# Larger MLP tiles, a token-major second layer, streamed weights, and attention and Fourier steps placed between the MLP's chunks

### What is the reference?

```python
scores = scale * np.matmul(q, k.transpose(0, 1, 3, 2))
mask_local = (rel >= 0) & (rel < 32)                       # heads 0 to 3
mask_strided = (rel >= 0) & (pos[None, :] % 32 == pos[:, None] % 32)   # heads 4 to 7
attn = softmax(np.where(masks, scores, -1e9))              # max taken off, sum + 1e-9
x = (attn @ v), heads side by side                         # (4, 576, 512)

h = x.transpose(0, 2, 1) @ U @ V                           # U (576, 32), V (32, 576)
u = x + h.transpose(0, 2, 1)
x2 = u + np.maximum(u @ w_ch1, 0.0) @ w_ch2                # (512, 2048), (2048, 512)

mixed = np.real(np.fft.fft(np.fft.fft(x2, axis=1), axis=2))
u2 = x2 + mixed
un = (u2 - mean) / np.sqrt(var + 1e-6)
out = u2 + np.maximum(un @ w2_ch1, 0.0) @ w2_ch2
```

### What was edited?

The kernel becomes one sequence of 192 slots, 96 to an MLP, without hardware loops. An MLP has six tiles of 384 tokens that cross batch borders, and still 16 chunks. The first layer is as before but 384 columns wide. The second layer is token-major: a 128x128 block of hidden values is stationary and 512 columns of weights stream past it, in three blocks of 128 tokens, so that the sums come out as rows of tokens and no transposes of them are needed. The residual of the first MLP is built from the tokens in DRAM and from one or two more matmuls per 128 tokens in a tile's first chunk. First-layer weights stream through a ring of four chunks and are loaded and split again for every tile (12 times 4 MB in place of twice); second-layer weights stay for the whole MLP and are replaced during the last tile of the first MLP.

Attention of batch 0 runs alone, in 14 pipelined steps. A step of batches 1 to 3 is put into each of 14 slots of tiles 0, 1 and 2. The Fourier stage and the layer norm are put, 15 slots a batch, from slots 48, 64, 98 and 114 on. Attention products become plain float32 matmuls, with the mask added by VectorE rather than by a matmul; tokens, the sums of the first MLP and the input of the second go through DRAM. Queries, keys and values are loaded by step, not by batch. GpSimd splits second-layer weights, ScalarE and VectorE the first-layer ones.

```diff
+TILE = 384
+TILES = BATCH * SEQ // TILE
+SUBS = TILE // P
+SLOTS = TILES * FT
+RING1 = 4
+A_SLOTS = 14
+D_START = (3 * FT, 4 * FT, 6 * FT + 2, 7 * FT + 2)
+D_SLOTS = 15
...
+def attention_at(g):
+    b, t = 1 + g // FT, g % FT
+    return (b, t) if b < BATCH and t < A_SLOTS else None
+def dft_at(g):
+    for b in range(BATCH):
+        if D_START[b] <= g < D_START[b] + D_SLOTS:
+            return b, g - D_START[b]
+    return None
...
+            def load_w1(h):
+                m, f = h // SLOTS, h % FT
+                if h >= RING1:
+                    sp.wait_ge(s_hid, h - RING1 + 1)
+                src = (w1_0, w1_1)[m][:, CT * P * f:CT * P * f + CT * P]
+                dst = w1_raw[:, h % RING1, :, :].rearrange("p c n -> p (c n)")
+                sp.dma_start(dst, src).then_inc(s_w1raw[h % RING1], 16)
+            def load_w2(k):
+                m, f = k // FT, k % FT
+                if k >= 4:
+                    sp.wait_ge(s_w2h, k - 3)
+                if m:
+                    sp.wait_ge(s_used, SLOTS - FT + f + 1)
+                src = (w2_0, w2_1)[m][:, DM * f:DM * f + DM]
+                sp.dma_start(w2_raw[:, f, :], src).then_inc(s_w2raw[k % 4], 16)
...
+                if g + 3 >= RING1 and g + 3 < 2 * SLOTS:
+                    load_w1(g + 3)
+                if g + 4 < FT:
+                    load_w2(g + 4)
+                at = attention_at(g)
+                if at:
+                    b, t = at
+                    if t + 2 < NQ:
+                        load_qkv(NQ * b + t + 2)
+                    if 0 <= t - 2 < NQ:
+                        store_tokens(NQ * b + t - 2)
+                if f >= FT - 2 and g < (BATCH - 2) * FT:
+                    load_qkv(NQ * (g // FT + 2) + f - FT + 2)
+                if SLOTS - FT + 1 <= g < SLOTS + 1:
+                    load_w2(FT + g - 1 - SLOTS + FT)
+                if f == 1 and tile:
+                    store_sums(tile - 1)
+                if f == 4 and tile:
+                    load_residual(tile)
+                if g == D_START[0] - 1:
+                    load_dft_constants()
+                for b in range(BATCH):
+                    if g == D_START[b] - 1:
+                        load_x2(b)
+                    if g == D_START[b] + 10:
+                        store_u2(b)
...
+            def relu_high(h):
+                act.wait_ge(s_hid, h + 1)
+                if h >= 2:
+                    act.wait_ge(s_used, h - 1)
+                nc.scalar.activation(hh[:, h % 2, :], bank[3 + h % 2][:, 0:TILE], ACT.Relu).then_inc(s_hh, 1)
...
+            def take_sums(tile):
+                dve.wait_ge(s_used, FT * (tile + 1))
+                dve.wait_ge(s_xr, 16 * tile + 16)
+                for j in range(SUBS):
+                    nc.vector.tensor_tensor(xr[:, j, :], bank[j][:], xr[:, j, :], ALU.add).then_inc(s_sum, 1)
...
+            def scores(a):
+                b, n = a // NQ, a % NQ
+                r, k, sl = rows_of(n), keys_of(n), a % QRING
+                pe.wait_ge(s_qkv[sl], 16 * (a // QRING + 1))
+                if a:
+                    pe.wait_ge(s_masked, a)
+                if n == 0 and b:
+                    pe.wait_ge(s_u, 2 * CT * b)
+                if n >= 3:
+                    pe.wait_ge(s_xt_sb, a - 2)
+                    pe.wait_ge(s_gacc, a - 2)
+                q = qkv_sb[:, sl, 0:2 * SROWS].rearrange("p (i r) -> p i r", i=PAIRS)
+                kk = qkv_sb[:, sl, 2 * SROWS:2 * SROWS + 2 * P].rearrange("p (i r) -> p i r", i=PAIRS)
+                for i in range(PAIRS):
+                    for j in range(2):
+                        half = slice(DH * j, DH * j + DH)
+                        ins = mm(bank[5 + j][0:r, k * i:k * i + k], q[half, i, 0:r], kk[half, i, 0:k],
+                                 start=True, stop=True)
...
+            def project(a):
+                b, n = a // NQ, a % NQ
+                r = rows_of(n)
+                if a == 0:
+                    pe.wait_ge(s_u4, 2)
+                pe.wait_ge(s_xl, a + 1)
+                if n >= NQ - 2:
+                    pe.wait_ge(s_u, 2 * CT * b + 2 * (n - NQ + 2) + 2)
+                mm(bank[6][:, 0:2 * P], u4[0:r, n, :], xh[0:r, a % 2, :], start=True, stop=False)
+                mm(bank[6][:, 0:2 * P], u4[0:r, n, :], xl[0:r, a % 2, :], start=False, stop=True).then_inc(s_g, 1)
...
+            def attention_first(b, t):
+                if t < NQ:
+                    scores(NQ * b + t)
+                if 0 <= t - 1 < NQ:
+                    probs_turned(NQ * b + t - 1)
+                if 11 <= t < 14:
+                    spread(b, 2 * t - 22)
+                    spread(b, 2 * t - 21)
+            def attention_second(b, t):
+                if 0 <= t - 1 < NQ:
+                    weighted(NQ * b + t - 1)
+                if 0 <= t - 2 < NQ:
+                    x_turned(NQ * b + t - 2)
+                    project(NQ * b + t - 2)
+                if t == 13:
+                    spread(b, 6)
+                    spread(b, 7)
...
-            def hidden(m, b, h, f):
-                gi = 2 * b + h
-                if f == 0:
-                    pe.wait_ge(s_ul[m], gi + 1)
-                if isinstance(b, int) and b == 0 and h == 0:
-                    pe.wait_ge(s_wsplit, 2 * FT * m + PIECES.index((0, f)) + 1)
-                if not (isinstance(b, int) and b == 0 and h == 0 and f < 2):
-                    pe.wait_ge(s_hl[m], FT * gi + f - 1)
-                dst = bank[4 + f % 2][:, 0:HALF]
                 for c in range(CT):
-                    mm(dst, w1h[:, f, c, :], uh[h][:, c, :], start=(c == 0), stop=False)
-                    mm(dst, w1h[:, f, c, :], ul[h][:, c, :], start=False, stop=False)
-                    ins = mm(dst, w1l[:, f, c, :], uh[h][:, c, :], start=False, stop=(c == CT - 1))
-                ins.then_inc(s_hid[m], 1)
-            def output(m, b, h, f):
-                gi = 2 * b + h
-                pe.wait_ge(s_hl[m], FT * gi + f + 1)
-                if isinstance(b, int) and b == 0 and h == 0:
-                    pe.wait_ge(s_wsplit, 2 * FT * m + PIECES.index((1, f)) + 1)
-                if f == 0 and not (isinstance(b, int) and b == 0 and h == 0):
-                    pe.wait_ge(s_y[m], gi)
-                for c in range(CT):
-                    cols, dst = slice(P * c, P * c + P), bank[c][:, 0:HALF]
-                    mm(dst, w2h[:, f, cols], hh[:, f % 2, :], start=(f == 0), stop=False)
-                    mm(dst, w2l[:, f, cols], hh[:, f % 2, :], start=False, stop=False)
-                    ins = mm(dst, w2h[:, f, cols], hl[:, f % 2, :], start=False, stop=(f == FT - 1))
-                ins.then_inc(s_used[m], 1)
...
+            def hidden(h):
+                tile, f = h // FT, h % FT
+                pe.wait_ge(s_w1l, h + 1)
+                if h >= 2:
+                    pe.wait_ge(s_hl, h - 1)
+                dst = bank[3 + h % 2][:, 0:TILE]
+                n, parts = splits(tile), len(parts_of(tile % TILES))
                 for c in range(CT):
+                    if f == 0 and c % 2 == 0:
+                        pe.wait_ge(s_ul, n + parts * (c // 2 + 1))
+                    mm(dst, w1h[:, h % RING1, c, :], uh[:, c, :], start=(c == 0), stop=False)
+                    mm(dst, w1h[:, h % RING1, c, :], ul[:, c, :], start=False, stop=False)
+                    ins = mm(dst, w1l[:, h % RING1, c, :], uh[:, c, :], start=False, stop=(c == CT - 1))
+                ins.then_inc(s_hid, 1)
+            def output(h):
+                tile, f = h // FT, h % FT
+                m, t = tile // TILES, tile % TILES
+                pe.wait_ge(s_hl, h + 1)
                 if t == 0:
+                    pe.wait_ge(s_w2l, FT * m + f + 1)
+                for j in range(SUBS):
+                    if f == 0 and tile:
+                        pe.wait_ge(s_sum, SUBS * (tile - 1) + j + 1)
+                    rows = slice(P * j, P * j + P)
+                    first = f == 0
+                    if f == 0 and m == 0:
+                        at = TILE * t + P * j
+                        for b in batches_of_rows(SUBS * t + j):
+                            col = PAD + at - SEQ * b
+                            mm(bank[j][:], v4[:, col:col + P], mix[:, b % 2, :], start=first, stop=False)
+                            first = False
+                    mm(bank[j][:], hh[:, h % 2, rows], w2h[:, f, :], start=first, stop=False)
+                    mm(bank[j][:], hh[:, h % 2, rows], w2l[:, f, :], start=False, stop=False)
+                    ins = mm(bank[j][:], hl[:, h % 2, rows], w2h[:, f, :], start=False, stop=(f == FT - 1))
+                ins.then_inc(s_used, 1)
...
-            def output_turned(b, h, t):
-                gi = 2 * b + h
-                n, slot = GROUPS * gi + t, (h + t) % 2
-                    pe.wait_ge(s_y[1], gi + 1)
-                if not (isinstance(b, int) and b == 0) or GROUPS * h + t >= 2:
-                    pe.wait_ge(s_osb, n - 1)
```

(125 more changed lines are left out.)

1556 lines of the change are left out of this document (668 added, 888 removed).

### What did one profiled run look like?

How to read it: one execution, slowest core, us unless ns; L and a number is a source line. 1 busy time by engine, 2 the same in 40 slices (tenths; PEclk the granted TensorE clock), 3 DMA queues, 4 the chain that set the end, 5 groups by cost and what they waited for, 6 DMA issues and landing times.

```text
span 1119.0 us, 19836 instructions
## 1 busy us (share of the span) xinstructions
PE 1059.1 (95%) x7922; PEld 1036.5 (93%) x7922; DVE 423.9 (38%) x952; ACT 319.2 (29%) x656; POOL 126.3 (11%) x102
## 2 busy tenths in 40 slices
PE   3999999999999999999987878999999999999998
PEld 3889889999999999999976777999999999999997
DVE  4557876512121212122237787632222222222222
ACT  3457764411111111111125654621111111111110
POOL 1556720000000000000004442000000000000000
PEclk9679999999999999999998888999999999999999
DMA  9848615300000000000010112421010101010010
GB/s 205 164 93 164 124 45 163 108 20 1 1 1 1 1 0 0 0 1 0 0 61 30 55 43 91 154 85 43 8 37 8 36 14 28 14 28 21 21 42 21
DMA packets 42408, 54.05 MB, mean 48 GB/s; under 512 B 24919, under 2 KB 25301, under 8 KB 40822
## 3 DMA queue, kind: packets, MB, share of 16 engines
q1 hardware_dynamic: 42358, 53.37, 18.8%
HBM read 43.92 MB, written 9.44 MB: 48 GB/s over the span
## 4 chain that ended last, share of the span: by engine, by line
PE 84%; DVE 7%; issue 3%; SPq 2%; ACT 2%; DMA 1%; POOL 0%; DVEq 0%; POOLq 0%; ACTq 0%
PE bank L1199 12%; PE bank L1214 12%; PE bank L1216 12%; PE bank L1200 12%; PE bank L1201 12%; PE bank L1215 12%; PE bank L1107 2%; PE bank L1084 2%; PE bank L1128 1%; SPq L285 1%; PE bank L1311 1%; PE bank L1094 1%; PE bank L1230 1%; PE bank L1274 1%; DVE eo L915 1%
## 5 line engine op out<-in xcount | busy, mean ns | idle before, releaser
L804 DVE SCALAR_TENSOR_TENSOR hl<-bank,hh 128x288 fp32r<-128x288 f32 x256 | 117.1, 458 | 559.1 <-ACT hh L498 559.1
L1199 PE MATMUL bank<-uh,w1h 128*128 128x288 f32 x1024 | 305.9, 299 | 4.0 <-DVE ul L799 2.9
L1200 PE MATMUL bank<-ul,w1h 128*128 128x288 f32 x1024 | 303.2, 296 | 0.0
L1201 PE MATMUL bank<-uh,w1l 128*128 128x288 f32 x1024 | 302.3, 295 | 0.0
L1214 PE MATMUL bank<-hh,w2h 128*128 128x288 f32 x1024 | 301.8, 295 | 0.1
L1216 PE MATMUL bank<-hl,w2h 128*128 128x288 f32 x1024 | 301.5, 294 | 0.0
L1215 PE MATMUL bank<-hh,w2l 128*128 128x288 f32 x1024 | 301.2, 294 | 0.0
L498 ACT ACTIVATE hh<-bank 128x288 fp32r<-128x288 f32 x256 | 105.3, 411 | 661.5 <-PE bank L1201 661.4
L1199 PEld LDWEIGHTS bank<-uh,w1h 128*128 128x128 f32 x1024 | 193.1, 189 | 4.8 <-issue 3.5
L1201 PEld LDWEIGHTS bank<-uh,w1l 128*128 128x128 f32 x1024 | 193.6, 189 | 0.0
L1200 PEld LDWEIGHTS bank<-ul,w1h 128*128 128x128 f32 x1024 | 193.4, 189 | 0.0
(11 more groups left out here) (124 smaller groups left out, 1083.7 us busy)
## 6 DMA issues: line engine op xcount, KB each, us to landing
wraw<-w SPq DMA_DIRECT2D x64, 256.0 KB, 2.8
k_loc_raw<-k_loc SPq DMA_DIRECT2D x8, 608.0 KB, 9.5
k_str_raw<-k_str SPq DMA_DIRECT2D x8, 576.0 KB, 9.7
residual<-x SPq DMA_DIRECT2D x24, 192.0 KB, 2.3
res<-residual SPq DMA_DIRECT2D x8, 576.0 KB, 4.6
result<-res SPq DMA_DIRECT2D x24, 192.0 KB, 2.1
v_loc_sb<-v_loc SPq DMA_DIRECT2D x4, 768.0 KB, 9.7
v_str_sb<-v_str SPq DMA_DIRECT2D x4, 630.0 KB
```

The lines of the kernel that those rows point to most:

```text
L804: nc.vector.scalar_tensor_tensor(hl[:, f % 2, :], bank[4 + f % 2][:, 0:HALF], 0.0, hh[:, f % 2, :].bitcast(f32), ALU.max, ALU.subtract).th ...
L1199: mm(dst, w1h[:, f, c, :], uh[h][:, c, :], start=(c == 0), stop=False)
L1200: mm(dst, w1h[:, f, c, :], ul[h][:, c, :], start=False, stop=False)
L1201: ins = mm(dst, w1l[:, f, c, :], uh[h][:, c, :], start=False, stop=(c == CT - 1))
```

### How long did it take before?

| What | Value |
|---|---|
| Time, median of 3 runs | 1105.54 us (1104.57 to 1107.97) |
| Span of the profiled execution | 1119.0 us |
| Busy TensorE (PE) | 1059.1 us, 95% |
| Busy VectorE (DVE) | 423.9 us, 38% |
| Busy ScalarE (ACT) | 319.2 us, 29% |
| Busy GpSimd (POOL) | 126.3 us, 11% |
| Chain that ended last | PE 84%, DVE 7%, issue 3%, SPq 2%, ACT 2%, DMA 1% |
| Six matmul lines of the MLPs (L1199 to L1201, L1214 to L1216) | 1024 matmuls each, 12% of the chain each |
| First MLP, from the last split of its input to its last tile | about 168 to 579 us |
| Second MLP | about 700 to 1112 us |

### What was predicted before the run?

TensorE was taken to bound the kernel; 72 + 792 + 76 + 54 + 5 + 6 + 30 = 1035 us of span, less 1.2%, gave about 1020 us. The prediction was 1018 us, range 985 to 1050 us.

### Faster or slower?

The edit cost 0.63% of the run time.

| | Before | After |
|---|---|---|
| Time, median | 1105.38 us (1104.57 to 1107.97, 4 runs) | 1112.78 us (1111.67 to 1113.78, 4 runs) |
| Ratio after / before | | 1.0063, 95% interval 1.0048 to 1.0077 |
| Span of the profiled execution | 1119.0 us | 1110.7 us |
| Matmul records | 7922 | 5584 |

The kernel became 0.6% slower. The profiled execution of before is a long one, with a mean granted clock of 0.966 where most of that kernel's had spans of about 1103 us and 0.978 to 0.981, so spans may not be compared across the two profiles, while their plain MLP tiles, all at a granted clock of 1.00, may.

The account below looks back on a forecast made before the run.

Parts of the forecast that it names:

- Until the MLP starts, batch 0's attention alone: Start of the kernel: batch 0's attention alone, with short loads before it, lasts until 72 us.
- 192 MLP slots, matmuls alone: MLPs: 173 ns for 384 columns, 227 ns for 512; slots of 4.12 us, 792 us where 256 chunks took 820.
- 33 attention steps in slots: Attention of later batches in MLP slots: 2.3 us a step instead of about 2.9, 76 us for 33 steps.
- Fourier matmuls in slots, and all stalls: Fourier batches in MLP slots: 4 x 13.5 us = 54 us of matmuls; stalls of the whole kernel: 30 us.
- Added residual matmuls and the end: Residual matmuls added for the first MLP cost 5 us; the kernel's end takes 6 us.
- From span to time: Whole kernel: the earlier table's 1.2% between span and time turns 1035 us of span into about 1020 us.
- TensorE bounds the kernel: Whole kernel: TensorE never idle in a steady MLP, 230.00 of 230.00 us; in the Fourier stage working 38.40 of 50.
- The stalls: Mainly VectorE or ScalarE waiting in order for Fourier constants, reloaded batch or GpSimd's pairs, holding up the ReLU: 30 us.
- The forecast's strongest counter-case: In 102 mixed slots, in-order engines each add over 1 us of wait, weights arrive late: 1120 us; slower given 0.03.
- The fixed part of a matmul: All MLP matmuls: 13 to 14 ns each that does not grow with columns, while 6144 matmuls become 4032.
- the two other stages: Attention and Fourier stages, together about 270 us of the table's span, no longer stand alone.

Follow-up runs that it names:

- the fastest run: Kernel after with early weight split, split table, earlier loads and fillers, then fillers, table splits and two batch starts moved: 1042.45 us, ratio 0.9408.

### Why was the prediction wrong?

The forecast was 1018 us, in a range of 985 to 1050 us, with 0.95 on faster. The kernel took 1112.8 us against 1105.4 us before. By its own terms, in microseconds of span (a slot is one of the 192 steps of the MLPs, one chunk of 128 hidden channels for a tile of 384 tokens; a tile has 16):

| Term | Predicted | Measured | Off by |
|---|---|---|---|
| Until the MLP starts, batch 0's attention alone | 72 | 79.6 | 8 |
| 192 MLP slots, matmuls alone | 792 | 805 (12 x 67.1) | 13 |
| 33 attention steps in slots | 76, and no waits of their own | 113 (3 x (105.4 - 67.8)) | 37 |
| Fourier matmuls in slots, and all stalls | 54 + 30 | 104 (tiles 3, 4, 6, 7 and 8 above plain ones) | 20 |
| Added residual matmuls and the end | 11 | 9 | -2 |
| Span | 1035 | 1110.7 | 76 |
| From span to time | -17 | +2 | 19 |

**The main cause of the measured outcome: the moved work brought waits with it. The new order on the in-order ScalarE and VectorE, and one slow transfer, made TensorE wait 57.1 us for the low part of its first-layer weights, and that took all that the larger tiles and the mixing saved.** From profile to profile attention went from 170 us to 193 us (79.6 us alone and 113 us in the slots), the Fourier stage from 115 us (111 us between the MLPs and 3 us in the tile behind) to 104 us, the MLPs from 827 us (with their output's transposes) to 809 us (with the added residual matmuls), and the end from 7 us to 4.5 us. Together that is 8 us less than a profile of before that is itself some 15 us longer than the usual execution.

Undoing the waits shows their size. With the weight split put ahead of the attention operations the kernel took 1082.9 us, with the table of 97 rows loaded as 96 and 1 it took 1090.7 us, with earlier loads on top of that 1080.3 us. With all of it and fillers (matmuls whose results nobody uses, which keep the clock up) it took 1046.6 us, 5.3% below the kernel before, and refined once more 1042.5 us. So with most of the waits and the low clock gone the time lies in the forecast's range.

Mixing had little to win in attention, where TensorE had been busy 68.12 of 70 us; in the Fourier stage it had been busy 91.5 of 121 us, at a granted clock of 0.83.

Point by point:

- **"TensorE bounds the kernel" was right for the steady MLP only.** Plain slots took 4.2 us, with no wait. The step that failed is the next one, that other work adds only its matmuls to a slot. An attention slot took 7.3 us where it took 5.7 to 6.7 us once the split of the next weights stood ahead of the attention operations. The forecast gave attention slots no wait and did not follow the ring through the two in-order engines: hidden layer, ReLU, low part, mask, four exponentials, weight split, hidden layer. An order turned in two places took 30 us away, with no work removed. 28 of the 37 us of this row are that wait. The other 9 us are the step itself, 2.6 us for each of 33 where the forecast took 2.3 us.
- **The stalls were named, and given 30 us for the whole kernel where about 80 us stood** (28 us in the attention tiles, and the 50 us by which the Fourier tiles exceed their 54 us of matmuls). The forecast named the Fourier tables, the reloaded tokens and GpSimd's pairs (sums and differences of a batch's tokens), and left attention out. One wait alone, for the table of 97 rows, was 27.0 us: 657 KB in 30.3 us. Moving the reader of that table three slots later changed nothing (1114.7 us), because the tokens behind it in the queue came as late.
- **The rest of the Fourier excess, 5 to 6 us a batch, was a wait and a slow clock behind it.** VectorE stood at its fold, the step that combines the pairs and that its weight splits queue behind, because the tokens were loaded only a slot earlier, and TensorE stood in turn, 3.5 to 4.7 us a tile in all. In the tile of batch 1:

```profile
522.00 0.69 PE L1080 MATMUL bank<-uh,w1h 128*128 128x384 f32 x1 [2.49 <-DVE w1l L774]
```

```profile
521.70:525.10 3.40, 3.10 (x10) 3.10 (x11) 1.60 (x5) 0.62 (x1) 1.72 (x2) 0.50 0.02 5
```

  (length, busy us and count of PE, PEld, DVE, ACT and POOL, granted clock, DMA share, GB/s). After 2.49 us without a matmul the granted clock was 0.50 until 525.1 us. Earlier loads took 3.7 us from this tile and 10 us from the kernel.
- **The forecast's strongest counter-case came close to what happened.** It had the in-order engines turn each of 102 mixed slots into a wait of over 1 us, for 1120 us, and with it 0.03 on slower. The waits were fewer than that: some 80 us, 27 us of them in one slot.
- **The fixed part of a matmul was right, and the gain from it was not.** The forecast drew 13 to 14 ns from the rates at 258 and 288 columns. Undisturbed matmuls took 120 ns at 256 columns, 133 ns at 288 and 173 ns at 384, which is 13.3 ns and 0.417 ns a column, and its slot of 4.12 us is what that line gives. But 512-column matmuls took 231 ns, not 227 ns, and the 384-column ones between them 177 ns, not 173 ns, so a slot took 4.20 us; this is the 13 us of the second row. The 16 tiles of before, put at 820 us, took some 816 us without their transposes. So the larger tiles saved 11 us of plain matmul time, not 28 us.
- **Streamed weights were no burden in plain slots, as the forecast assumed.** Leaving the loads and the splits out left plain slots at 4.2 us and the whole at 1059.2 us. Of these 54 us some 27 us lie in attention tiles, where the order alone was at fault, and 24 us in Fourier tiles, where place and work of the splits weren't told apart.
- **The solo stretch ran at the low clock.** The forecast's 72 us are what it took with fillers (73 us, and 72 us at best), when the score matmuls of a step took 0.71 us. Without them the same matmuls took 1.22 us, a step 5.6 to 6.3 us, and the stretch 79.6 us.
- **From span to time.** The forecast took 1.2% off its span, because the profiled execution of before was 1.2% longer than the median. The span of after is 0.2% below its own time, so this put 19 us in the forecast for nothing. The profile of before has this stretch in its attention (columns as above):

```profile
35.00:69.00 34.00, 34.00 (x165) 30.87 (x165) 11.55 (x33) 14.92 (x30) 15.59 (x11) 0.50 0.57 117
```

  Its mean granted clock was 0.966, where executions of 1104 to 1108 us had 0.978 to 0.981. By an estimate from these numbers the difference is about 30 us at half speed, or 15 us of time, the whole excess of this execution. That it lies in these 34 us is likely and not shown; if so, attention usually ended near 155 us and not 170 us, and mixing cost it more than the profiles say.
- **A reading.** The forecast gave the two other stages together about 270 us; the table it rests on gives 168 + 121 = 289 us. Its sum doesn't use this.

Without the solo stretch and the step from span to time, the sign would still have been wrong: the waits and sizes of attention slots and of the Fourier slots, 57 us above the forecast, decide it.

What stays open: how much of the remaining Fourier excess (82 to 86 us a tile in the fastest run, where 67.1 + 13.5 us would do) would go if the normalisation and the split of the next tile could not meet. Two attempts only moved it. Why the slots with 512-column matmuls are 0.08 us longer than their parts is open too, and so is whether batch 0's attention could be brought below the 72 us of the fastest run.

### What carries over to other kernels?

Work of another stage put into the slots of a kernel whose main engine is full can save that stage's idle time at most, so first sum the main engine's own time in it. Then follow, engine by engine and in program order, the ring that the slot closes: an in-order engine that does the urgent split after someone else's exponentials makes a full engine wait at a load of 50%. Before trusting a large load in such a slot, look at its rows: a table of 97 rows landed after 30.3 us where 96 and 1 rows took under 11 us, and took everything queued behind it along.

### What did the runs show of the hardware?

- **A transfer of 97 rows moved at 22 GB/s.** 657 KB took 30.3 us, with a DMA share of 0.05 while it was alone, and a 645 KB table of 128 rows issued right behind it 31.6 us. As 96 rows and 1 row the first was there in under 11 us, and the other table after 6.7 us.
- **The granted clock can read 1.00 where TensorE runs at half speed.** In the kernel after, until its first long stretch of dense matmuls, the windows say 1.00:

```profile
40.00:50.00 10.00, 8.05 (x41) 6.56 (x41) 5.04 (x25) 4.31 (x18) 0.96 (x2) 1.00 0.28 88
```

  Yet eight score matmuls take 1.22 us there and 0.71 us in the run with a filler in each step. In the run with one dense stretch the same part of the timeline reads 0.50:

```profile
40.00:50.00 10.00, 8.15 (x44) 6.79 (x40) 4.42 (x24) 5.42 (x22) 0.72 (x1) 0.50 0.24 70
```

  with the same 1.22 us. So the record seems to begin with the first change of the clock, and the pace of a known matmul is the better witness before it. The Trainium skill, "TensorE: Matmul & The Clock Gate", section "What's actually happening", has 1.2 GHz as the engine's default state; the 1.22 us agree.
- **After a stall the clock was at half too.** Behind the one of 27 us matmuls of 384 columns followed each other at 0.32 us, with a granted clock of 0.50 from 434 to 439 us, against 0.177 us in plain slots; behind one of 2.49 us they did so until 525.1 us, with 0.50 from 521.7 us on.
- **A float32r matmul (fp32r in the rows, the type of the high and low parts), each with a 128x128 stationary block loaded for it, took 13.3 ns and 0.417 ns a column where nothing disturbed it**: 120 ns at 256 columns, 133 ns at 288, 173 ns at 384. With 512 columns it took 231 ns, 4 to 5 ns above that line, for a reason that these runs don't settle. Cutting 512 columns in two cost 0.04 us a slot of nine, not the 0.12 us of nine fixed parts.
